# Linear attention, mixture of experts and gated feed-forward on one core: a one-word VectorE scratch buffer folded into a free column of the constants

## The edit

`weak` no longer has a buffer of its own: it is the word in partition 0, column 4 of the constants `cst`, a [128, 12] buffer of which columns 0 to 3 hold constants and the others nothing. The instruction at L960 writes it there and the one at L223 reads it there. Nothing is done to the instructions themselves or to their order. The buffers that are created after `weak` on the left side (of the attention, the experts and the feed-forward) begin 32 bytes lower in each partition; those created before it, and the ring, stay.

```
@@ Routing.__init__
         self.table = sb("table", [1, 288], I32)
-        self.weak = sb("weak", [1, 1])
@@ moe_chain
         cst = sb("cst", [128, 12])
         flag = sb("flag", [1, 1], I32)
         routing = Routing(nc, sb, X, ident, E)
+        routing.weak = cst[0:1, 4:5]
```

## The program it belongs to

```
# attention: B,H,S,D = 4,8,768,48; per head a complex decaying state S (D x D)
mag = sqrt(a_re^2 + a_im^2);  scale = min(mag, 0.999) / (mag + 1e-6);  ar, ai = a_re*scale, a_im*scale
for t in range(S):
    S_re, S_im = ar*S_re - ai*S_im + outer(k_t, v_t), ar*S_im + ai*S_re
    y[t] = q_t @ S_re
# routing and experts: x is [3072, 384], E = 8 experts, F = 1024
do_compute = x @ w_skip > 0;  e = argmax(x @ w_gate);  gate = softmax(x @ w_gate)[e]
x[do_compute] += gate * (relu(x @ w1[e]) @ w2[e])
# dense feed-forward, 384 -> 2048 -> 384
h = x @ w_in;  out = (h * sigmoid(h)) @ w_out
```

## Where the time went without the edit

| | |
|---|---|
| time before, median of 3 | 882.48 us (881.82 to 884.42) |
| the profiled execution | 883.17 us, span 881.4 us |
| granted TensorE clock, mean | 0.987 |
| TensorE matmul busy | 836.0 us (95%), 5194 instructions |
| VectorE busy | 357.5 us (41%), 668 |
| ScalarE busy | 347.4 us (39%), 606 |
| GpSimd busy | 160.4 us (18%), 193 |
| chain that ended last | PE 91%, DVE 3%, issue 2%, ACT 2%, DMA 1% |

### Its profile

How to read it: one execution, slowest core, us unless ns; L and a number is a source line. 1 busy time by engine, 2 the same in 40 slices (tenths; PEclk the granted TensorE clock), 3 DMA queues, 4 the chain that set the end, 5 groups by cost and what they waited for, 6 DMA issues and landing times.

```text
span 881.4 us, 13204 instructions
## 1 busy us (share of the span) xinstructions
PE 836.0 (95%) x5194; PEld 748.7 (85%) x5194; DVE 357.5 (41%) x668; ACT 347.4 (39%) x606; POOL 160.4 (18%) x193
## 2 busy tenths in 40 slices
PE   1499999999999799999999999999999999999997
PEld 0278888798899589999998889998999889988997
DVE  1588868868765422224413122122132122122112
ACT  6888988888652131111112222222222222222221
POOL 2101112612503306454300001001001001001001
PEclk9899999999999899999999999999999999999999
DMA  9999878555433496999720001000000000000000
GB/s 171 168 176 245 117 100 123 113 93 82 100 128 119 136 199 168 272 233 250 215 72 1 1 0 36 1 1 36 1 1 36 1 1 36 1 1 36 0 1 36
DMA packets 174165, 77.31 MB, mean 88 GB/s; under 512 B 151592, under 2 KB 167304, under 8 KB 174096
## 3 DMA queue, kind: packets, MB, share of 16 engines
q1 hardware_dynamic: 169168, 60.54, 34.0%
q0 software_dynamic: 4928, 15.84, 6.7%
HBM read 60.80 MB, written 15.59 MB: 87 GB/s over the span
## 4 chain that ended last, share of the span: by engine, by line
PE 91%; DVE 3%; issue 2%; ACT 2%; DMA 1%; POOL 0%; SPq 0%; DVEq 0%; ACTq 0%; POOLq 0%
PE f_pU L1699 23%; PE f_pO L1705 22%; PE e_pH L1435 9%; PE e_pY L1449 8%; PE sc L516 5%; PE kvp L530 3%; PE tq L498 2%; PE tk L503 2%; PE yp L541 2%; PE yp L543 2%; PE cs L473 2%; PE cs L111 2%; PE cs L486 1%; PE cs L487 1%; PE cs L93 1%
## 5 line engine op out<-in xcount | busy, mean ns | idle before, releaser
L1699 PE MATMUL f_pU<-f_xT,wi 128*128 128x512 f32 x864 | 216.1, 397 | 0.8 <-DVE f_xT L1640 0.8
L1705 PE MATMUL f_pO<-wo,gT 128*128 128x384 f32 x1152 | 215.9, 338 | 0.0
L1705 PEld LDWEIGHTS f_pO<-wo,gT 128*128 128x128 f32 x1152 | 204.8, 188 | 7.7
L1699 PEld LDWEIGHTS f_pU<-f_xT,wi 128*128 128x128 f32 x864 | 161.4, 188 | 33.0 <-DVE f_xT L1640 1.2
L1656 DVE TENSOR_TENSOR gT<-g,gT 128x512 fp32r<-128x512 f32 x96 | 66.6, 693 | 289.1 <-ACT gT L1683 282.0
L1678 ACT ACTIVATE g<-f_pU 128x512 f32<-128x512 f32 x96 | 57.4, 598 | 301.2 <-PE f_pU L1699 301.2
L1646 POOL DMA_INDIRECT out<-o,row_of x24 | 24.1, 1005 | 422.7 <-DVE o L1667 416.3
L1435 PE MATMUL e_pH<-e_xT,ring 128*128 128x224 f32 x384 | 76.2, 360 | 0.2 <-DVE e_xT L1548 0.2
L1435 PEld LDWEIGHTS e_pH<-e_xT,ring 128*128 128x128 f32 x384 | 74.4, 195 | 0.8 <-issue 0.4
L1449 PE MATMUL e_pY<-hT,ring 128*128 128x224 f32 x384 | 74.1, 353 | 0.0
L1449 PEld LDWEIGHTS e_pY<-hT,ring 128*128 128x128 f32 x384 | 72.1, 190 | 0.0
(11 more groups left out here) (196 smaller groups left out, 1009.6 us busy)
## 6 DMA issues: line engine op xcount, KB each, us to landing
ring<-in_moe_w SPq DMA_DIRECT2D x16, 1536.0 KB, 9.2
ring<-in_a_re SPq DMA_DIRECT2D x8, 576.0 KB, 8.1
ring<-in_a_im SPq DMA_DIRECT2D x8, 576.0 KB, 8.4
ring<-in_q SPq DMA_DIRECT2D x8, 576.0 KB, 7.8
ring<-in_k SPq DMA_DIRECT2D x8, 576.0 KB, 8.1
vraw<-in_v SPq DMA_DIRECT2D x8, 576.0 KB, 5.5
xs<-zero SPq DMA_DIRECT2D x9, 343.9 KB, 8.5
part<-in_moe_w_in POOLq DMA_DIRECT2D x12, 256.0 KB, 6.8
```

Of the source, the lines that this page charges most:

```text
L1699: mm = pe.matmul(pU[f % 2][:, :], wi[:, pw, c, f * 128:(f + 1) * 128], xT[b % 2][:, px, c, :], start=(k == 1), stop=(k == NK * len(TERMS)))
L1705: mm = pe.matmul(pO[t][:, 0:DM], gT[f % GB][:, pg, t * 128:(t + 1) * 128], wo[:, pw, f, :], start=(f == 0 and k == 0), stop=(f == NF - 1 a ...
```

## Expected

TensorE was taken to bound the kernel nearly everywhere, busy for 420.9 of 426.4 us in the feed-forward. Direct terms and buffer move summed to 0 us on 882.5 us, so 882.5 us was forecast, between 880 and 886.

## On the chip

The kernel needs nearly the same time, 0.41% less.

| | before | after |
|---|---|---|
| median of 7 runs | 882.87 us (881.82 to 884.42) | 879.26 us (877.87 to 879.88) |
| ratio after / before, 95% interval | | 0.9959 (0.9948 to 0.9970) |
| span of the profiled execution | 881.4 us | 876.3 us |
| granted TensorE clock, mean | 0.987 | 0.985 |
| first up matmul of the feed-forward starts at | 470.6 us | 468.5 us |

The kernel is faster by 0.41%, 3.6 us.

The account below looks back on a forecast made before the run.

Parts of the forecast that it names:

- The direct cost: The two touched VectorE instructions, 135 ns at 266.7 us and 136 ns at 298.7 us: 0 ns removed, 0 ns added.
- the 32-byte move of the later buffers: Every later left-side buffer shifts by 32 bytes; engines and transfers were expected not to care, so 0 us.
- The path to slower: Between 40 and 150 us, transfers into moved buffers (`vraw`) dearer: 3 us, so 885.5 us; slower by over 0.3%: 0.23.
- A gain: Reads or writes at the buffers' new places collide less; no size in us given; faster by over 0.3%: 0.12.

## Review

### Why the prediction was wrong

**The direct cost: right.** The prediction put the two touched instructions (135 ns and 136 ns on VectorE) at nothing removed and nothing added; after the change they take 136 ns each. With the word in the constants but an unused 4-byte buffer where its own buffer had been, the kernel took 882.32 us, ratio 1.0000 (0.9990 to 1.0009) to the kernel before.

**The step that failed: the 32-byte move of the later buffers was put at 0 us.** The prediction saw that every later buffer on the left side moves by 32 bytes, wrote "If engines and transfers do not care for that, as I expect, nothing follows", and had no row to show that TensorE's spacing depends on an address. It does depend on the layout. At an unchanged full clock, each of the feed-forward's blocks of nine up and twelve down matmuls lasted 4227, 4226, 4198 or 4209 ns before and lasts 4180, 4180, 4189 or 4178 after. The feed-forward, in which TensorE is the bound, shrank from 405.73 to 402.66 us; that is 3.07 of the 3.6 us by which the medians differ.

**The cause: the places of the feed-forward's left-side buffers against the right-side ones.** With an unused buffer that puts the experts' and the feed-forward's buffers back, and attention's left at the new places, the time is 882.26 us and the feed-forward takes 405.7 us. Most of the gain needs the move of `wo`, the moving rows of the down matmuls. With only `wi` moved among the feed-forward's buffers it took 405.45 us; with `wi` and `wo` moved, 402.46 us, and 878.64 us in all; with also `gT3`, `g0` and `o` moved, which is the changed kernel, 402.66 us. So `wo` makes 2.99 us once `wi` has moved; what it makes alone is not shown.

**Not an alignment rule.** With all left buffers 32 bytes above their old places, hence on the same side of a 64-byte boundary as in the changed kernel, the feed-forward took 404.2 us, half the gain. With the right side moved down by 32 bytes and the left untouched it took 404.2 us as well, and the blocks agree to 1 ns. So the distance between the two sides is what counts.

**Which two accesses meet: TensorE's own two operands at the end of the kernel, open in the rest.** Weights and moving rows of the same matmuls lie on the two sides (`gT0` to `gT2` right, `wo` left; `f_xT` right, `wi` left). In the last 36 down matmuls nine run while ScalarE, VectorE and GpSimd are idle, and still take 1580 ns before, 1584 in the changed kernel and 1560 with `gT3`, `g0` and `o` put back, where all 36 follow each other at 173 or 174 ns. What these nine read is `wo` and `gT`, so their own two operands are what is left there. In these 36 the change itself gains 2 ns (6167 to 6165): its gain lies in the blocks ahead of them, where ScalarE and VectorE also write `gT0` to `gT2` on the right, and no kernel without those writes was run. Of their left-side buffers `gT3`, `g0` and `o` the place is worth 0.2 us in all. A finer theory tried on the way, that up and down matmuls each depend on their own pair alone, was wrong in those blocks: moving only `wi` changed four blocks' up sums from 8426 to 8401 ns and their down sums from 8434 to 8453.

The Trainium skill, page "TensorE: Matmul & The Clock Gate", section "Step-by-step: what each phase is for", tells of two independent read ports, one for the moving operand and one for the weights. By that alone the distance between the two should not matter, and these runs do not bear out such independence: the same matmuls take 405.7, 404.2 or 402.7 us by layout, and the last ones differ with no other engine at work. The Trainium skill, page "SBUF — State Buffer", section "Operand start alignment", asks that an fp32 operand start at a multiple of 4 bytes, and says that this is about legality, not speed; the runs agree, since every layout here is legal and the times differ by 0.4%.

**The rivals that were named.** The path to slower, dearer transfers into moved buffers, did not happen: a load of `vraw` lands in 5.4 us against 5.5. Attention's new places as a whole are worth nothing measurable: with an unused buffer behind them, so that only they are moved, the kernel takes 882.26 us, ratio 1.0002, and in the profiles attention's 42 `YT` instructions span 203.8 us before and after. A gain was named too, "if reads or writes at the new places collide less", but only as less likely than a loss, with 0.12 for over 0.3%; since nothing in the profile told the sign, the range should have reached as far down as up.

**The profiles say more than the medians.** The two spans differ by 5.1 us, 2.1 of them ahead of the feed-forward. Those go with two stretches at half clock (1.2 GHz). The first begins while TensorE idles in the first 40 us: it ended at 46.6 us in one profile and 44.1 in the other, and at 45.2 in a kernel whose attention is laid out as in the changed one. It gives 1.3 us; 0.8 us more come at the second, which ended at 312.8 and 310.3 us. They are not put down to the change.

### What to carry to other kernels

A buffer that is added, dropped or resized moves everything allocated behind it on its side, and in this kernel, whose feed-forward runs TensorE nearly without a gap, that alone was worth 0.1 to 0.4%. So an edit with a gain of that size is to be compared with a kernel in which an unused buffer restores the old places, before the edit itself is credited. And where such a stage is the bound, two or three paddings of 32 bytes, on the left and on the right side, are a cheap thing to try: the best of the layouts here takes 402.5 us for what the old one did in 405.7.

### What was not expected of the hardware

- The spacing of float32r matmuls depends on where the left-side and right-side buffers stand to each other in a partition: 405.7 us at the old distance, 402.7 at 32 bytes less, 404.2 at 32 bytes more, for the same 2016 matmuls at full clock.
- It is exact: away from the edges of a batch, block lengths repeat within 1 ns, and the same distance reached by moving either side gives the same lengths (4207, 4168, 4205, 4207 ns).
- It is not additive: `wi` moved alone gains 25 ns per four blocks in the up matmuls and costs 19 ns in the down matmuls, whose operands had not moved.
- At the end of the kernel it shows with no other engine at work: 36 down matmuls (384 columns, float32r) start 173 or 174 ns apart in the best layout, and up to 185 ns apart in the changed one.
